# Unnormalised attention rows, double-buffered queries and keys, and inverse sums multiplied in the FFN, in a one-core attention and mixture-of-experts kernel

## The chip, the cores and the metric

The kernel runs on one core of one Trainium2 chip. The metric is the device time of one execution in microseconds (us), and the time before is the median of three runs. The engines are TensorE (PE in the profile, its weight loads PEld), VectorE (DVE), ScalarE (ACT), GpSimd (POOL) and the queue engine SyncE (SP).

## The reference

```python
def attention(q, k, v, tau):           # q, k, v: 4 batches x 8 heads x 576 positions x 64, float32
    scores = matmul(q, k^T) / sqrt(64)
    thresh = max(scores, axis=-1) - tau
    scores = where(scores >= thresh, scores, -1e9)
    attn = exp(scores - max(scores, axis=-1))
    attn = attn / (sum(attn, axis=-1) + 1e-9)
    return matmul(attn, v)

x = attention(...)                      # laid out as 2304 tokens x 512
h = x @ w_in                            # 512 -> 2048
x = (h - tanh(h)) @ w_out               # 2048 -> 512
# top-1 of 8 experts by x @ w_gate; each token through its expert's relu MLP (512 -> 1024 -> 512),
# scaled by its softmax weight and by sigmoid(x @ w_output_gate) of that expert
```

## The kernel before

There are three phases, one after the other: attention, the dense FFN (feed-forward network) with the gate, and the experts. Each engine has its program written out by hand, in order, and semaphores alone tie the engines together; nothing is planned by a scheduler. Matrix products that need full precision are made of "high" and "low" parts: a high part is a value rounded to the engine's fast 32-bit format, and the low part is what is left over.

**Attention.** The 32 heads make 16 pairs, and an iteration (`ITERS` = 8, hardware loop `Fori`) takes two pairs, that is four heads' rows, in `GROUPS` = 9 groups. A group has two score tiles (a = 0 and 1), each 128 query rows by 576 keys, in PSUM as two halves of 288 columns. In eight of the nine groups a tile belongs to one head; in the middle one (g = `NK` = 4) each tile holds the last 64 rows of both heads of a pair, and its score products run over both heads. For a group, in this order of data:

- `scores` (line 620): for each half, the product with the low keys `klo` and the one with the high keys `khi`. The stationary operand `qst` holds high query values in 64 partitions and low ones in the other 64, and `klo` and `khi` hold the same keys in both halves, so every score product uses all 128 rows of the array. That is 4 products per tile, 8 per tile in the middle group.
- DVE takes the row maximum (`row_max`, line 1021) and makes a threshold and an exponent bias in one small instruction (`threshold`, line 1026); ACT takes the exponential (line 891, `prob`); DVE masks and sums (`mask`, line 1032).
- PE transposes `prob` (lines 631 and 639), ACT copies the result out of PSUM (lines 900 and 903). DVE makes the inverse of the row sums (lines 1037 and 1042), PE turns it into a layout along the free dimension with products by the identity (line 645, 642 in the middle group), and it comes out with the tail copy.
- PE multiplies by `v` (`times_v`, line 667), stationary 128 rows by 64 columns, two heads side by side in the array; DVE multiplies by the inverse (`normalise`, lines 1054 and 1060) into `xpair`, which SP stores to `x_dram`.

PE's order in a group is: scores 0, transposes 0 of the group before, scores 1, `times_v` of the group before that, transposes 1, the tail transpose with the inverse's products. Scores of tile a wait until the mask of the same tile a group earlier is done, since the score tile has one buffer. GpSimd loads the high parts of queries and keys (lines 384 and 386), subtracts to get the low ones (lines 395 and 402), and does the same for the FFN weights (`win_lo`, line 430); one buffer per pair, so the loads of an iteration wait for the last scores of the one before. SP loads the raw values, `v` and the raw weights.

**FFN.** Six blocks of 384 tokens, 16 steps f in each. `hidden` (line 718) is 12 products; ACT takes tanh (line 925); DVE takes the difference and splits it (`gelu_free`, lines 1110 to 1115); `down` (line 726) is 9 products of the step f - 2. A block's tokens are loaded twice, raw by SP into `x_lo` and rounded by GpSimd into `x_hi`, and GpSimd subtracts (line 493). In block 0, DVE also makes the low part of `w_out` (line 1104, `split_wout`) ahead of each step's `gelu_free`, from pieces that SP loads (lines 322 and 334).

**Experts.** Tables, scattered rows and expert weights; the change touches only where scratch values of the tables lie.

## Time and profile before

| | |
|---|---|
| median of 3 runs | 1086.04 us (1084.86 to 1089.9) |
| profiled execution: its time, its span | 1092.08 us, 1090.5 us |
| busy, share of the span: PE | 1024.0 us, 94% |
| DVE, ACT, POOL | 553.1 us (51%), 333.8 us (31%), 402.6 us (37%) |
| granted TensorE clock, mean | 0.983 of full speed |
| DMA, mean over the span | 144 GB/s |

The page divides the span into 40 slices. In slices 2 to 12 (attention) both PE and DVE show 9 tenths or more; in the FFN PE alone does; around slice 28 PE falls while the gate's tables are made. An average over the span therefore says little: what a change is worth has to be read in its own stretch. A line of the timeline gives start, duration, engine, source line, instruction, the tile written and read, the shape, and in square brackets the engine's idle time before it and what ended it. "128*128" or "128*64" in a matrix product's row is the part of the array that its stationary operand fills, rows by columns. Rows of matrix products have modelled ends and overlap, so their starts are what counts.

### The profile page before, as it was taken

The numbers are of one execution on the slowest core, as the hardware profiler recorded it, in microseconds if no ns is written. First come the engines' busy times: TensorE is split into PE (matmuls) and PEld (weight loads), VectorE is DVE, ScalarE is ACT, GpSimd is POOL, SyncE is SP. The second block draws the span as 40 slices with busy tenths as digits, with TensorE's granted clock in tenths as the row PEclk, the third lists the DMA queues.
The fourth block names the chain that finished last, engine by engine and source line by source line (L and its number), as shares of the span: only waits on it lengthen the run. The fifth ranks groups of instructions, "written<-read, shape, count | busy, mean of one in ns | idle before, by whom it ended". The sixth has DMA issues, their size and how long they took to land.

```text
span 1090.5 us, 21877 instructions
## 1 busy us (share of the span) xinstructions
PE 1024.0 (94%) x6809; PEld 879.8 (81%) x6810; DVE 553.1 (51%) x1423; ACT 333.8 (31%) x621; POOL 402.6 (37%) x410
## 2 busy tenths in 40 slices
PE   3999999999999999999999999998399999999894
PEld 3788888888888989989898898997288888888783
DVE  3899999999985543434334434343323222232221
ACT  2666666666661111121111111212022222222120
POOL 5546354454622010120200301004576665757540
PEclk9999999999999999999999999999599999999998
DMA  7675656567425250030300300005698778787510
GB/s 220 188 239 150 204 177 208 163 200 222 147 51 147 68 145 1 21 67 1 87 0 0 87 0 29 1 1 200 204 412 308 250 240 275 247 263 241 192 69 19
DMA packets 60929, 156.53 MB, mean 144 GB/s; under 512 B 10590, under 2 KB 22878, under 8 KB 56800
## 3 DMA queue, kind: packets, MB, share of 16 engines
q1 hardware_dynamic: 34688, 74.51, 22.0%
q0 software_dynamic: 23184, 76.05, 21.6%
q10 hardware_dynamic: 3024, 5.53, 1.6%
q8 instruction: 21, 0.34, 0.1%
q14 instruction: 12, 0.10, 0.0%
HBM read 139.78 MB, written 17.59 MB: 144 GB/s over the span
## 4 chain that ended last, share of the span: by engine, by line
PE 75%; DVE 12%; DMA 5%; issue 3%; POOL 1%; POOLq 1%; ACT 0%; SPq 0%; DVEq 0%
PE psum L718 18%; PE psum L726 17%; PE psum L860 10%; PE psum L840 9%; PE psum L620 7%; PE psum L667 5%; DVE rowmax_sb L1021 4%; DVE prob L1032 4%; PE psum L631 4%; DMA w_sb<-w_experts 2%; PE psum L645 1%; PE psum L771 1%; PE psum L850 1%; DVE thr L1026 1%; DMA out<-y_out,y_tok 1%
## 5 line engine op out<-in xcount | busy, mean ns | idle before, releaser
L543 POOL TENSOR_TENSOR w_sb<-w_raw,w_sb 128x1024 f32 (+1 forms) x64 | 150.8, 2386 | 90.7 <-DMA w_sb<-w_experts 90.7
L1110 DVE TENSOR_TENSOR g<-psum,tanh 128x384 f32<-128x384 f32 x96 | 53.4, 557 | 231.3 <-ACT tanh L925 231.2
L891 ACT ACTIVATE prob<-psum,thr 128x576 f32<-128x576 f32 x144 | 106.8, 742 | 127.2 <-DVE thr L1026 127.2
L925 ACT ACTIVATE tanh<-psum 128x384 f32<-128x384 f32 x96 | 47.2, 492 | 292.4 <-PE psum L718 292.4
L718 PE MATMUL psum<-x_hi,win_hi 128*128 128x384 f32 x384 | 132.5, 345 | 1.3 <-DVE g L1110 1.3
L718 PE MATMUL psum<-x_hi,win_lo 128*128 128x384 f32 x384 | 129.2, 336 | 0.0
L718 PE MATMUL psum<-x_lo,win_hi 128*128 128x384 f32 x384 | 128.9, 336 | 0.0
L620 PE MATMUL psum<-klo,qst 128*128 128x288 f32 x320 | 104.8, 344 | 25.3 <-POOLq L462 15.7
L519 POOL DMA_INDIRECT routed<-rows,slot x18 | 19.2, 1066 | 294.4 <-DVE slot L1180 290.8
L840 PE MATMUL psum<-w_sb,xt_hi 128*128 x368 | 119.3, 405 | 2.8 <-DVE xt_lo L1256 2.3
L860 PE MATMUL psum<-w_sb,ht_hi 128*128 x368 | 116.6, 398 | 4.5 <-DVE ht_lo L1262 4.0
L1021 DVE TENSOR_REDUCE rowmax_sb<-psum 128x1 f32<-128x576 f32 x144 | 108.7, 755 | 23.7 <-PE psum L620 23.7
L1032 DVE SCALAR_TENSOR_TENSOR prob<-psum,thr,prob 128x576 f32<-128x576 f32 x144 | 116.5, 809 | 0.4
L726 PE MATMUL psum<-wout_hi,g_lo 128*128 128x512 f32 x288 | 114.0, 396 | 0.0
L726 PE MATMUL psum<-wout_lo,g_hi 128*128 128x512 f32 x288 | 113.6, 394 | 0.0
L726 PE MATMUL psum<-wout_hi,g_hi 128*128 128x512 f32 x288 | 112.6, 391 | 0.9 <-DVE g_lo L1115 0.6
L620 PEld LDWEIGHTS psum<-klo,qst 128*128 128x128 f32 x320 | 61.7, 193 | 40.1 <-DVE prob L1032 17.8
L631 PE MATMUL psum<-ident,prob 128*128 128x128 f32 x576 | 91.6, 282 | 0.3 <-ACT probt L900 0.3
L620 PE MATMUL psum<-khi,qst 128*128 128x288 f32 x320 | 90.9, 300 | 0.0
L840 PEld LDWEIGHTS psum<-w_sb,xt_hi 128*128 128x128 f32 x368 | 68.6, 191 | 18.7 <-issue 3.7
L860 PEld LDWEIGHTS psum<-w_sb,ht_hi 128*128 128x128 f32 x368 | 68.2, 190 | 18.5 <-issue 5.2
L667 PE MATMUL psum<-probt,vm 128*64 128x128 f32 (+1 forms) x1280 | 80.6, 269 | 0.5 <-ACT tailt L903 0.5
(149 smaller groups left out, 1806.5 us busy)
## 6 DMA issues: line engine op xcount, KB each, us to landing
w_raw<-w_experts SPq DMA_DIRECT2D x64, 512.0 KB, 4.8
w_sb<-w_experts POOLq DMA_DIRECT2D x32, 1024.0 KB, 9.4
raw<-qk SPq DMA_DIRECT2D x16, 640.0 KB, 5.1
khi<-qk POOLq DMA_DIRECT2D x16, 640.0 KB, 5.3
qst<-qk POOLq DMA_DIRECT2D x16, 576.0 KB, 4.4
xr<-routed ACTq DMA_DIRECT2D x21, 257.0 KB, 5.2
raw<-qk SPq DMA_DIRECT2D x16, 288.0 KB, 4.2
x_t<-xpair SPq DMA_DIRECT2D x16, 288.0 KB, 2.2
```

The costliest lines, as they stand in the source:

```text
L543: pool.tensor_tensor(w_sb[:, columns(o + EW, CH)], raw_part[:, n * CH:n * CH + CH], w_sb[:, columns(o, CH)], ALU.subtract).then_inc(wlo_re ...
L620: last = pe.matmul(score[a][:, half, :], q_stationary(s, h, t), k[:, h, o:o + HALF], start=j == 0, stop=j == len(terms) - 1)
L631: last = pe.transpose(pt[a][:, k * P:k * P + P], prob[g % 3][:, o + k * P:o + k * P + P], ident[:, :])
L667: last = pe.matmul(ot[a * HD:a * HD + HD, out_at:out_at + width], st, mv, start=k == 0, stop=k == NK)
L718: last = pe.matmul(hps[f % 2], w[:, o:o + P], x[:, c, :], start=c == 0 and n == 0, stop=c == DC - 1 and n == 2)
L726: last = pe.matmul(yps[j], g[f % 4][:, t], w[:, f * D:f * D + D], start=f == 0 and n == 0, stop=f == FC - 1 and n == 2)
L840: last = pe.matmul(h3[b], x[:, c * P:c * P + P], w_sb[:, bass.ds(o + lo, BANK)], start=c == 0 and n == 0, stop=c == DC - 1 and n == 2)
L860: last = pe.matmul(y3, h[:, f * P:f * P + P], w_sb[:, bass.ds(o + lo, D)], start=f == 0 and n == 0, stop=f == EC - 1 and n == 2)
L891: act.activation(two(prob[g % 3][:, a * SEQ:a * SEQ + SEQ]), score[a], ACT.Exp, bias=thr[:, a, 1:2], scale=SCALE).then_inc(exp_ready, 1)
L1021: dve.tensor_reduce(rowmax_sb[:, a:a + 1], score[a], AX.XY, ALU.max).then_inc(max_ready, 1)
L1032: dve.scalar_tensor_tensor(tile, score[a], thr[:, a, 0:1], tile, ALU.is_ge, ALU.mult, accum_out=rowsum[:, a, 0:1]).then_inc(prob_ready, 1)
L1110: dve.tensor_tensor(g_sb[f % 2][:, :], hps[f % 2], tanh_sb[f % 2][:, :], ALU.subtract).then_inc(g_ready, 1)
```

## The change

- `klo` is packed: head 0 of a pair in partitions 0 to 63, head 1 in 64 to 127. In the eight ordinary groups the product with the low keys takes the 64 partitions of one head (64 rows of the array); the one with the high keys keeps 128. In the middle group a block-diagonal stationary `qtail` takes both heads' low products in one, 6 products per tile.
- Queries are scaled by 1/8 when they are split, so the exponent bias is the negated maximum itself, and one `tensor_reduce` makes both thresholds of a group. ACT no longer waits for the threshold.
- The inverse sums leave the group: row sums of an iteration are gathered, turned once per iteration by one transpose, inverted, and stored to a DRAM array `inverse`. `normalise`, the inverse's products and `rowsum_eps` are gone; ACT copies the unnormalised product out (`copy_out`).
- PE's order in a group becomes scores 0, scores 1, all 9 transposes of the group before, `times_v` of the one before that. `prob` and `probt` have two buffers instead of three.
- `qst`, `khi` and `klo` have two buffers per pair; GpSimd loads and splits them an iteration ahead of their use; the hardware loops of attention hold two iterations each.
- In the FFN, SP loads a token block and its inverses (broadcast over 64 partitions); GpSimd multiplies, ACT rounds the high part (GpSimd in block 0), GpSimd subtracts. In block 0 `gelu_free` comes ahead of `split_wout`; the first two pieces of `w_out` are loaded before attention ends.

The diff, cut to its core:

```diff
+        klo = [[sb1(f"klo{b}{s}", [P, KW], f32r) for s in range(2)] for b in range(2)]
+        khi = [[sb1(f"khi{b}{s}", [P, 2, KW], f32r) for s in range(2)] for b in range(2)]
+        raw = [sb1(f"raw{s}", [P, SEQ + KW]) for s in range(2)]
+        qtail = [[sb1(f"qtail{b}{s}", [P, 2 * TAIL], f32r) for s in range(2)] for b in range(2)]
+        qst = [[sb1(f"qst{b}{s}", [P, 2 * SEQ + TAIL], f32r) for s in range(2)] for b in range(2)]
...
+        def q_low(b, s, a):
+            return qst[b][s][low_rows(a), a * (SEQ + TAIL):a * (SEQ + TAIL) + SEQ]
 
...
-        def load_x(engine, into, k, loaded):
...
+        def load_x(engine, k):
+
+            s = k % 2
             for n in range(2):
                 t = k % 3 * TB + n * (TB // 2)
-                engine.dma_start(into[:, :, n * (TB // 2):(n + 1) * (TB // 2)],
-                                 x_dram[k // 3 * 2 + t // SEQ].rearrange("c p n -> p c n")[:, :, t % SEQ:t % SEQ + TB // 2]).then_inc(loaded, 16)
+                batch, at, into = k // 3 * 2 + t // SEQ, slice(t % SEQ, t % SEQ + TB // 2), slice(n * (TB // 2), (n + 1) * (TB // 2))
+                engine.dma_start(x_lo[s].bitcast(f32)[:, :, into],
+                                 x_dram[batch].rearrange("c p n -> p c n")[:, :, at]).then_inc(x_loaded[s], 16)
+                for a in range(2):
+                    engine.dma_start(x_hi[s].bitcast(f32)[a * HD:a * HD + HD, :, into],
+                                     inverse_dram[batch, :, a, at].unsqueeze(0).to_broadcast([HD, DC, TB // 2])).then_inc(x_loaded[s], 16)
+
+        X_HIGH = (7, 9, 11, 13)
...
+                    if s == 1 and not more:
+                        sp.wait_ge(scores_ready, TILES * ITERS)
+                        for f in range(2):
+                            sp.dma_start(wout_raw[f], w_out[:, f * D:f * D + D]).then_inc(woutraw_loaded[f], 16)
...
+                sp.wait_ge(rinv_ready, it + 1)
+                for s in range(2):
+                    o = s * 2 * (NK + 1)
+                    sp.dma_start(inverses[2 * it + s][:, 0:NK * P].rearrange("a (g n) -> g a n", n=P), rinv[o:o + 2 * NK, :]).then_inc(rinv_stored, 16)
+                    sp.dma_start(inverses[2 * it + s][:, NK * P:SEQ], rinv[2 * NK + s:2 * NK + s + 1, :].rearrange("p (a n) -> p a n", a=2)).then_inc(rinv_stored, 16)
...
+                pool.dma_start(klo[b][s][:, :], qk_packed[p][:, SEQ:]).then_inc(qkhi_loaded[s], 16)
+                pool.dma_start(by_head(qst[b][s]), qk[p][:, 0:2 * SEQ].rearrange("d (a n) -> d a n", a=2)).then_inc(qkhi_loaded[s], 16)
+                pool.dma_start(khi[b][s][:, :, :], qk[p][:, 2 * SEQ:].rearrange("d (a n) -> d a n", n=KW)).then_inc(qkhi_loaded[s], 16)
...
+            def split_qk(it, s, b):
+
+                pool.wait_ge(raw_loaded[s], 16 * it + 16)
+                pool.wait_ge(qkhi_loaded[s], QK_PARTS * it + QK_PARTS)
+                pool.tensor_tensor(klo[b][s][:, :], raw[s][:, SEQ:], klo[b][s][:, :], ALU.subtract).then_inc(qklo_ready[s], 1)
+                pool.wait_ge(qklo_ready[s], 2 * it + 1)
+                n = 4 * it + 2 * s - 2
...
+                    if a == 1:
+                        pool.wait_ge(qlow_ready, n + 1)
+                    pool.tensor_tensor(q_low(b, s, a), raw[s][low_rows(a), 0:SEQ], q_low(b, s, a), ALU.subtract).then_inc(qlow_ready, 1)
...
+                pool.tensor_scalar(by_head(qst[b][s]), by_head(qst[b][s]), SCALE, None, ALU.mult).then_inc(qklo_ready[s], 1)
...
+            def next_iteration(it, b):
+
+                load_qk_hi(it + 1, 0, b)
                 load_w_hi(it)
-                split_qk(it, 1)
+                load_qk_hi(it + 1, 1, b)
                 for s in range(2):
                     split_win(it, s)
-
...
+            def prepare_x(k):
+
+                s = k % 2
+                pool.wait_ge(x_loaded[s], 16 * X_PARTS * (k // 2 + 1))
                 for c in range(DC):
-                    last = pool.tensor_tensor(x_lo[k % 2][:, c, :], x_lo[k % 2][:, c, :], x_hi[k % 2][:, c, :], ALU.subtract)
-                last.then_inc(x_split, 1)
+                    n = DC * k + c
+                    x = win_raw[c % 2][:, 0:TB] if k == 0 else x_sb[c % 2][:, :]
+                    wait(pool, x_split, n - 1)
+                    pool.tensor_tensor(x, x_lo[s].bitcast(f32)[:, c, :], x_hi[s].bitcast(f32)[:, c, :], ALU.mult).then_inc(x_scaled, 1)
+                    if k == 0:
+                        pool.wait_ge(x_scaled, n + 1)
+                        pool.tensor_copy(x_hi[s][:, c, :], x).then_inc(xhi_ready, 1)
+                    pool.wait_ge(xhi_ready, n + 1)
...
                 heads = [0, 1] if head is None else [head]
                 for half in range(2):
                     o = half * HALF + (TAIL if a == 0 else 0)
-                    terms = [(h, k) for h in heads for k in (klo[s], khi[s])]
-                    for j, (h, k) in enumerate(terms):
-                        last = pe.matmul(score[a][:, half, :], q_stationary(s, h, t), k[:, h, o:o + HALF],
-                                         start=j == 0, stop=j == len(terms) - 1)
+                    if head is None:
+                        pe.matmul(score[a][:, half, :], qtail[b][s][:, :], klo[b][s][:, o:o + HALF], start=True, stop=False)
+                    else:
+                        of_head = slice(head * HD, head * HD + HD)
+                        pe.matmul(score[a][:, half, :], q_stationary(b, s, head, t)[of_head, :], klo[b][s][of_head, o:o + HALF],
+                                  start=True, stop=False)
+                    for h in heads:
+                        last = pe.matmul(score[a][:, half, :], q_stationary(b, s, h, t), khi[b][s][:, h, o:o + HALF],
+                                         start=False, stop=h == heads[-1])
+                if (g, a) == SUMS_AT and not (isinstance(it, int) and it == 0):
+                    pe.wait_ge(eps_ready, it)
+                    last = pe.transpose(turned_sums, sum_eps[:, :], ident[:, :])
                 last.then_inc(scores_ready, 1)
 
...
-            def transposes_tail(it, g):
...
-                        last = pe.matmul(tl[a * HD:a * HD + HD, P:2 * P], rinv[:, a:a + 1].to_broadcast([P, HD]), ident[:, :], start=True, stop=True)
-                last.then_inc(transposed, 1)
-
...
-                r = g % 3
-                pe.wait_ge(copied, 3 * G + 3)
-                wait(pe, norm_ready, G)
+                pe.wait_ge(copied, 2 * G + 2)
...
-            def group(it, g, start):
-
-                scores(it, g, 0)
+            def group(it, g, b, start=False):
+
+                scores(it, g, 0, b)
+                scores(it, g, 1, b)
                 if g >= 1 or not start:
-                    transposes(*before(it, g, 1), 0)
-                scores(it, g, 1)
+                    transposes(*before(it, g, 1), 0, (b + g + 1) % 2)
+                    transposes(*before(it, g, 1), 1, (b + g + 1) % 2)
                 if g >= 2 or not start:
-                    times_v(*before(it, g, 2))
...
+                act.wait_ge(max_ready, n + 1)
+                wait(act, transposed, 2 * (GROUPS * it + g - 1))
+                act.activation(two(prob[r][:, a * SEQ:a * SEQ + SEQ]), score[a], ACT.Exp,
+                               bias=negmax[:, a, 0:1]).then_inc(exp_ready, 1)
...
+            def copy_out(it, g):
+
...
+                    s, t = (0, g) if g < NK else (1, g - NK - 1)
+                    last = act.activation(xpair[s][:, t * P:t * P + P], ot[:, 0:P], ACT.Copy)
+                else:
+                    for s in range(2):
+                        last = act.activation(xpair[s][:, NK * P:SEQ], ot[:, s * TAIL:s * TAIL + TAIL], ACT.Copy)
+                last.then_inc(out_copied, 1)
+
...
+            def x_high(k, s, c):
+
+                act.wait_ge(x_scaled, DC * k + c + 1)
+                act.activation(x_hi[s][:, c, :], x_sb[c % 2][:, :], ACT.Copy).then_inc(xhi_ready, 1)
...
-            def normalise(it, g):
-
-                r = g % 3
-                dve.wait_ge(pv_ready, GROUPS * it + g + 1)
-                if g == 0:
-                    wait(dve, x_stored[0], 16 * it)
-                if g == NK:
-                    wait(dve, x_stored[1], 16 * it)
-                if g != NK:
-                    s, t = (0, g) if g < NK else (1, g - NK - 1)
-                    last = dve.tensor_tensor(xpair[s][:, t * P:t * P + P], ot[:, 0:P], tailt[r][:, P:2 * P], ALU.mult)
-                else:
-                    for s in range(2):
-                        for a in range(2):
-                            h = slice(a * HD, a * HD + HD)
-                            o = (1 + s) * P + a * TAIL
-                            last = dve.tensor_tensor(xpair[s][h, NK * P:SEQ], ot[h, s * TAIL:s * TAIL + TAIL],
-                                                     tailt[r][h, o:o + TAIL], ALU.mult)
-                last.then_inc(norm_ready, 1)
...
+                dve.tensor_reduce(negmax[:, a, 0:1], score[a], AX.XY, ALU.max, negate=True).then_inc(max_ready, 1)
...
+                dve.tensor_reduce(thr[:, :], negmax[:, :, :], AX.X, ALU.add, negate=True).then_inc(thr_ready, 1)
...
+            def inverses(it):
+
+                wait(dve, rinv_stored, 64 * it)
+                dve.reciprocal(rinv[0:TILES, :], turned_sums[0:TILES, :]).then_inc(rinv_ready, 1)
+
...
+                    gelu_free(k, f)
                     if start:
                         split_wout(f)
-                    gelu_free(k, f)
```

## Rows read from the trace of the kernel before

**Rows 1.** Busy us by stretch: PE, PEld, DVE, ACT, POOL (instructions); clock, DMA share, GB/s.
```profile
40.00:320.00 280.00, 272.54 (x2899) 227.91 (x2900) 262.11 (x748) 180.06 (x329) 138.45 (x186) 1.00 0.59 180
340.00:745.00 405.00, 404.39 (x2130) 365.56 (x2129) 165.73 (x405) 64.36 (x131) 42.30 (x47) 1.00 0.14 38
```
**Rows 2.** Waits of PE in 40 to 320 us: total, times, longest.
```profile
PE psum L620 <- DVE prob L1032: 6.5, 15, 0.9
```
**Rows 3.** Timeline of DVE: row maximum of the middle group, five iterations apart.
```profile
75.53 0.76 DVE L1021 TENSOR_REDUCE rowmax_sb<-psum 128x1 f32<-128x576 f32 x1 [0.76 <-PE psum L620]
...
266.72 0.76 DVE L1021 TENSOR_REDUCE rowmax_sb<-psum 128x1 f32<-128x576 f32 x1 [0.74 <-PE psum L620]
```
**Rows 4.** Timeline of PE and PEld through one ordinary group of attention.
```profile
129.97 0.19 PEld L620 LDWEIGHTS psum<-klo,qst 128*128 128x128 f32 x1 [0.17 <-issue]
129.97 0.40 PE L620 MATMUL psum<-klo,qst 128*128 128x288 f32 x1
130.21 0.29 PE L620 MATMUL psum<-khi,qst 128*128 128x288 f32 x1
...
130.47 0.30 PE L620 MATMUL psum<-khi,qst 128*128 128x288 f32 x1
130.60 0.60 PE L631 MATMUL psum<-ident,prob 128*128 128x128 f32 x4
...
131.44 0.29 PE L620 MATMUL psum<-khi,qst 128*128 128x288 f32 x1
131.66 0.85 PEld L667 LDWEIGHTS psum<-probt,vm 128*64 128x64 f32 x16 [0.17 <-issue]
...
132.91 0.66 PE L631 MATMUL psum<-ident,prob 128*128 128x128 f32 x4
133.40 0.27 PE L639 MATMUL psum<-ident,prob 128*128 128x128 f32 x1
133.60 0.20 PEld L645 LDWEIGHTS psum<-ident,rinv 128*64 128x64 f32 x4 [0.17 <-issue]
133.60 0.44 PE L645 MATMUL psum<-ident,rinv 128*64 128x128 f32 x4
133.97 0.19 PEld L620 LDWEIGHTS psum<-klo,qst 128*128 128x128 f32 x1 [0.17 <-issue]
```
**Rows 5.** Timeline of PE: the same place after the middle group, inverse in 128*128.
```profile
312.10 0.27 PE L639 MATMUL psum<-ident,prob 128*128 128x128 f32 x1
...
312.21 0.38 PE L642 MATMUL psum<-ident,rinv 128*128 128x128 f32 x2
```
**Rows 6.** Timeline of DVE in the group of rows 4.
```profile
130.80 0.76 DVE L1021 TENSOR_REDUCE rowmax_sb<-psum 128x1 f32<-128x576 f32 x1 [0.23 <-PE psum L620]
131.48 0.15 DVE L1037 TENSOR_REDUCE rowsum_eps<-rowsum 128x2 f32<-128x4 f32 x1
...
132.82 0.81 DVE L1032 SCALAR_TENSOR_TENSOR prob<-psum,thr,prob 128x576 f32<-128x576 f32 x1
```
**Rows 7.** Groups by line, GpSimd: count, busy us, mean ns, idle time ahead, releasers.
```profile
L395 POOL TENSOR_TENSOR qst<-raw,qst 64x288 fp32r<-64x288 f32 x64 | 50.5, 814 | 82.0 <-DMA khi<-qk 82.0
L402 POOL TENSOR_TENSOR klo<-raw,khi 128x320 fp32r<-128x320 f32 x60 | 50.3, 870 | 1.2
...
L384 POOL DMA_DIRECT2D qst<-qk x16 | 11.8, 735 | 59.1 <-PE psum L620 56.5 <-issue 1.2 <-POOLq L1331 0.8
```
**Rows 8.** Timeline of the start: GpSimd's first split, PE's first product.
```profile
10.91 4.33 POOL L395 TENSOR_TENSOR qst<-raw,qst 64x288 fp32r<-64x288 f32 x4 [5.35 <-DMA khi<-qk]
...
15.67 0.61 PE L620 MATMUL psum<-klo,qst 128*128 128x288 f32 x1 [15.67 <-POOLq L462]
```
**Rows 9.** Timeline of the FFN's first steps.
```profile
335.64 0.44 PE L718 MATMUL psum<-x_hi,win_hi 128*128 128x384 f32 x1 [1.28 <-DVE g L1110]
...
342.05 0.69 DVE L1104 TENSOR_TENSOR wout_lo<-rows,wout_hi 128x512 fp32r<-128x512 f32 x1 [3.42 <-DMA rows<-w_out]
...
346.22 0.39 PE L726 MATMUL psum<-wout_hi,g_hi 128*128 128x512 f32 x1
```

More of the change, by code:

```diff
@@ L47, in build @@
     ITERS = PAIRS // 2
+    assert ITERS % 2 == 0 and qk_packed.shape[2] == SEQ + KW
     GROUPS = 2 * NK + 1
@@ L142, in build @@
         x_lo.append(sb2("x_lo1", [P, DC, TB], f32r))
+        x_sb = [sb2(f"x_sb{n}", [P, TB]) for n in range(2)]
         tanh_sb = [sb2(f"tanh{s}", [P, TB]) for s in range(2)]
@@ new lines, in group @@
+            def group(it, g, b, start=False):
+                exponentials(it, g, 0, (b + g) % 2)
+                exponentials(it, g, 1, (b + g) % 2)
+                if g >= 1 or not start:
+                    copies(*before(it, g, 1), (b + g + 1) % 2)
+                if g >= 2 or not start:
+                    copy_out(*before(it, g, 2))
+            act.wait_ge(qkhi_loaded[0], QK_PARTS)
+            act.activation(by_head(qst[0][0]), by_head(qst[0][0]), ACT.Copy, scale=SCALE).then_inc(q_scaled, 1)
@@ L921, in tanh @@
+            for g in range(GROUPS):
+                group(ITERS - 1, g, 1)
+            copies(ITERS - 1, GROUPS - 1, (ITERS * GROUPS - 1) % 2)
+            copy_out(ITERS - 1, GROUPS - 2)
+            copy_out(ITERS - 1, GROUPS - 1)
+            act.wait_ge(rinv_ready, ITERS)
             def tanh(k, f):
@@ L1064, in group @@
-            def group(it, g, start):
-                old = g >= 1 or not start
-                row_max(it, g, 0)
-                if old:
-                    sum_eps(*before(it, g, 1))
-                threshold(it, g, 0)
-                if old:
-                    inverse(*before(it, g, 1))
-                row_max(it, g, 1)
-                threshold(it, g, 1)
-                mask(it, g, 0)
-                if g >= 2 or not start:
-                    normalise(*before(it, g, 2))
-                mask(it, g, 1)
@@ new lines, in threshold, with mask @@
+            def threshold(it, g):
+                dve.wait_ge(max_ready, TILES * it + 2 * g + 2)
+                dve.tensor_reduce(thr[:, :], negmax[:, :, :], AX.X, ALU.add, negate=True).then_inc(thr_ready, 1)
+            def mask(it, g, a, r):
+                n = TILES * it + 2 * g + a
+                dve.wait_ge(exp_ready, n + 1)
+                if a == 0:
+                    dve.wait_ge(thr_ready, GROUPS * it + g + 1)
+                tile = two(prob[r][:, a * SEQ:a * SEQ + SEQ])
+                dve.scalar_tensor_tensor(tile, score[a], thr[:, a:a + 1], tile,
+                                         ALU.is_ge, ALU.mult, accum_out=rowsum[:, columns(n, 1)]).then_inc(prob_ready, 1)
@@ new lines, in add_eps, with group @@
+            def add_eps(it):
+                dve.wait_ge(prob_ready, TILES * it + TILES)
+                dve.tensor_scalar(sum_eps[:, 0:TILES], rowsum[:, columns(TILES * it, TILES)], EPS, None, ALU.add).then_inc(eps_ready, 1)
+            def inverses(it):
+                wait(dve, rinv_stored, 64 * it)
+                dve.reciprocal(rinv[0:TILES, :], turned_sums[0:TILES, :]).then_inc(rinv_ready, 1)
+            def group(it, g, b, start=False):
+                if g == 1 and not start:
+                    add_eps(it - 1)
+                if (g, 0) == SUMS_AT and not start:
+                    dve.wait_ge(scores_ready, scores_seen(it, g, 0))
+                    inverses(it - 1)
+                row_max(it, g, 0)
+                row_max(it, g, 1)
+                threshold(it, g)
+                mask(it, g, 0, (b + g) % 2)
+                mask(it, g, 1, (b + g) % 2)
@@ L1093, in _ @@
-            normalise(ITERS - 1, GROUPS - 2)
-            normalise(ITERS - 1, GROUPS - 1)
-            dve.wait_ge(norm_ready, GROUPS * ITERS)
+                    group(2 * j + 1, g, 1)
+                for g in range(GROUPS):
+                    group(2 * j + 2, g, 0)
+            for g in range(GROUPS):
+                group(ITERS - 1, g, 1)
+            add_eps(ITERS - 1)
+            dve.wait_ge(scores_ready, TILES * ITERS + 1)
+            inverses(ITERS - 1)
+            dve.wait_ge(out_copied, GROUPS * ITERS)
```

384 lines of the change are left out of this document (185 added, 199 removed).

## The prediction

> **What bounds the kernel now.** I read the busy times by stretch first. In attention PE is busy 272.5 of 280 us and DVE 262.1; in the FFN PE is busy 404.4 of 405 us and nothing else comes near [rows 1]. So the FFN can't be shortened by anything that this change does, and only attention, its start and its end can move. Two engines near full in attention leave open which of them sets the pace. The waits answer it: in 280 us PE waits for the masks of DVE 6.5 us in all [rows 2]; DVE's row maxima wait for PE's scores in the group that I follow [rows 6]. PE is the bound, by little.
>
> The row maximum of the middle group comes at 75.53 us and, five iterations later, at 266.72 us [rows 3]: 191.19 / 5 = 38.24 us an iteration, 4.25 us for each of 9 groups, 306 us for 8 iterations.
>
> An ordinary group of PE lasts from 129.97 to 133.97 us, 4.00 us without a wait for another engine [rows 4]. The eight score products and the first four transposes take 1.69 us (to 131.66), `times_v` 1.25 (to 132.91), four transposes 0.49 (to 133.40), the tail transpose 0.20, the inverse's products 0.37. Within a run of like products a score product starts 0.13 us after the one before (130.47 to 130.60) and a transpose 0.11 us. Four times in the group the weight loads idle 0.17 us, and each time the shape changes between 128*128 and 128*64. It isn't the semaphores: the inverse's products follow the tail transpose with no wait between, and start 0.20 us after it as 128*64 [rows 4], but 0.11 us after it in the middle group, where they are 128*128 [rows 5]. So a change of shape delays what follows: the product after it starts 0.22 us after a 288-column one (131.44 to 131.66) in place of 0.13, so 0.09 more, and the second product starts 0.24 us after the first (129.97 to 130.21), 0.11 more, since the first one's weights hadn't been loaded ahead.
>
> **The change, part by part.**
>
> *Score products.* This is the part that decides. In the eight ordinary groups the low product now has 64 rows by 128 columns, the high one 128 by 128, and the order stays low, high, low, high in each tile. With scores 1 behind scores 0, that is 7 changes of shape inside 8 products, and one ahead of them, which the change from 128*64 gave before. No row shows a change in the number of rows, only one in columns. Bounds from the nearest rows: 0 (like products, 0.13 us apart [rows 4]), and 0.09 + 0.11 = 0.20 us for each (the 128*64 rows, where the array is emptied and the load then lies bare). A gain is excluded: the columns streamed stay 288, and high and low products need the same rows, so nothing can run side by side. I take the upper one, 0.20: the only change of shape that the trace has behaves so, and both are the same sort of thing, a partition of the array that a product in flight still uses. Keep 0 for the range.
>
> The Trainium skill bears on this: TensorEngine Tiling (Array Packing), section Tiling Modes, Key Properties, says that going over to another tiling mode, and not only to another tile, drains the engine, and it counts 64x128 among the modes. The trace agrees for 128*64 (0.20 us for 0.11 [rows 4, 5]); that 64*128 counts as well no row here shows. By the rule alone my value stands; by like products only, the first rival does.
>
> So an ordinary group of PE becomes: 7 spacings of 0.13 + 0.20 = 0.33 us, 2.31; the last product's bare load and stream 0.11 + 0.13 = 0.24; nine transposes at 0.11, 0.99; the change to 128*64, 0.09; `times_v` 1.25 with the change out of it. Sum 4.88 us. The inverse's products and their two changes (0.20 - 0.11 + 0.37 = 0.46 us) are gone in that sum. The middle group has no 64-row product: 12 score products, 0.11 + 12 x 0.13 = 1.67, and the same rest, 4.00 us. One iteration is 8 x 4.88 + 4.00 = 43.04 us, 4.80 more than 38.24; eight give +38.4 us.
>
> *DVE and ACT.* DVE loses `normalise`, the small sum and inverse, and one threshold. From [rows 6]: an instruction that waits for nothing starts 0.68 us after a maximum; then come the second maximum, 0.76, a threshold of 0.15 and two masks of 0.81: 3.2 us, with handoffs some 3.3. PE waits for it nowhere: counted from the start of scores 1, these are there after 4 x 0.33 + 0.2 = 1.5 us, the first mask ends at 3.3 and the second at 4.1; the next scores 0 begin at 4.88 - 1.32 = 3.56, the next scores 1 at 4.88. ACT gains the copy out of 128 columns, and queues it behind the copies of the next group; PE needs it one group later. Nothing of this is on the path, so it gives nothing.
>
> *GpSimd and the queues in attention.* Per iteration: low keys 2 x 2 x 0.87 us, low queries 4 x 2 x 0.81, the unchanged four of `win_lo` at no more than the same 0.81, 13.2 us together [rows 7]. Scaling of 1152 columns twice is not shown; between next to nothing and the rate of L402 (0.87 / 320 x 1152 = 3.1 us each) I take the latter, 6.3. Four small copies, at most 0.81 each: 3.3. Eight issues at 0.74: 5.9. That is some 29 us of 43, an iteration ahead of need, so hidden; the cover is gone only if an iteration falls under 29 us. Nor does the double buffering give anything: PE waits for masks alone [rows 2], never for keys.
>
> *Start and end.* GpSimd's first split takes 4.33 us from 10.91 us, and PE starts at 15.67 [rows 8]. Now ACT scales and DVE subtracts, one pass of 1152 columns and two of 576 (0.81 each by L1032 [rows 6]; ACT's I put at twice that, 1.6): start at about 10.9 + 1.6 + 1.6 = 14.1, so -1.6 us, with bounds 0 and -3. At the end the last tail transpose and its copy no longer lie between the last two `times_v`; gain up to one `times_v`, 1.25 us [rows 4], loss up to the same for the transpose of the sums: I count 0.
>
> *FFN.* PE's stall of 1.28 us at 335.64 goes, since `gelu_free` no longer stands behind the split that waits for `w_out`. What is late next is the third piece: it landed at 342.05 us with the product at 346.22 needing it [rows 9], 3.5 us to spare after its own 0.69. Ahead of it SP now has four stores of inverses and four more loads: 8 issues at no more than the 0.74 us of [rows 7], 5.9 us; with a product due 1.28 us sooner that is at most 3.7 us of stall, at least none. Net I take 0, between -1.3 and +2.4. Then each block has eight GpSimd passes for four, and four ACT passes. PE idles 0.6 us in the 405 us of the FFN with the four passes there [rows 1], so four more cost at most as much: +0.3. The cover: loads go out behind step 3 of 16, GpSimd multiplies a chunk, and ACT asks for the first at step 8, five steps of 405 / 96 = 4.2 us later; if it were lost, ACT stands and with it tanh and PE, 4.2 us for each step of delay in each of five blocks.
>
> *Sum:* 38.4 - 1.6 + 0 + 0 + 0.3 = +37.1 us on the profiled execution's 1092.08, which lies 6.0 us above the median of 1086.04. Against the median: 1123 us. A change price of 0.17 to 0.23 us moves it by 7 x 64 x 0.03 = 13 us either way: 1110 to 1137.
>
> **Rivals.**
>
> *A. A change in rows costs nothing.* Then PE needs 0.11 + 8 x 0.13 + 0.99 + 0.09 + 1.25 = 3.48 us for an ordinary group, and DVE's 3.3 us chain, whose second mask releases the next scores 1, ends near 3.5 too. Iteration 8 x 3.5 + 4.0 = 32.0, so -6.2 x 8 = -50 us, and with start and FFN -51: 1035 us, faster. For it: no row shows a cost for a row shape, and every other part of the change is sound by the rows. Against: the only sort of change shown costs 0.20 us at every one of the four places [rows 4]. GpSimd's 29 us would still fit, with 3 to spare.
>
> *B. Only part is paid*, for instance only on the way to fewer rows (4 of 8), or without the bare load (0.09 to 0.11 each). An ordinary group is then 3.48 + 7 x 0.1 = 4.18 us, an iteration 37.4, -0.8 x 8 = -6, with start -8: 1078. No change at all (within 0.5%, 5.4 us) needs a price of 0.10 to 0.13 us; that band is narrow.
>
> *C. A holds, and supply becomes the bound:* loads of an iteration wait for the scores of the one before last, and GpSimd's 29 us, with landings that it waits for between, fill 36 us. Then 8 x (36 - 38.24) = -18, 1067 us. Against it: splits are an iteration ahead.
>
> **How the numbers follow.** Full price 0.54, A 0.29, B 0.13 (0.06 of it in the band of no change), C 0.04. Within 0.5% is about what a measurement of this kernel can tell from no change. Faster: A, C and the rest of B, 0.40; same 0.06; slower 0.54. The likeliest time is 1123 us, its own range 1110 to 1137. The range over the cases has to reach A: 1030 to 1137.
>
> **What would show it.** Right: in an ordinary group the score products of 64 rows and of 128 rows start about 0.33 us apart, weight loads idle ahead of each, a group lasts near 4.9 us and the middle one is the shorter; DVE waits over 1 us a group for scores. Wrong: score products 0.13 us apart as now, groups near 3.5 us, PE then waiting for the second mask (A); an iteration with a stall of PE on GpSimd's split (C). The FFN's start should lose its 1.28 us stall and show a wait for `w_out` at the third step, if anywhere.

## The result and the profile after

The changed kernel takes 1131.64 us, median of 4 runs (1129.13 to 1133.21), beside 1086.24 us of the kernel before on the same chip (4 runs, 1084.86 to 1089.9): ratio 1.0386, 95% interval 1.0358 to 1.0413. It is slower. The execution that was profiled took 1129.13 us with a span of 1127.5, 37.0 us more than the span before.

The busy times by stretch, columns as in [rows 1]; the second stretch is the FFN, which begins later now:

```profile
40.00:320.00 280.00, 279.36 (x2343) 208.12 (x2337) 198.38 (x423) 159.56 (x301) 158.82 (x162) 1.00 0.51 165
400.00:780.00 380.00, 378.93 (x1996) 342.37 (x1994) 172.51 (x378) 69.72 (x145) 52.38 (x51) 1.00 0.13 36
```

Three things are to be seen in the first line. PE is busy all of the 280 us, where it had 7.5 us to spare in [rows 1]. It does fewer instructions in them (2343 for 2899). Part of that is only that fewer iterations pass in 280 us now; per iteration PE does 360 for 396 and DVE 65 for 102, while ACT and GpSimd do about as many as before. So PE and DVE have less to do, and the stage takes longer. DVE has gone from 94% busy to 71%, so the work that the change takes off it was taken off an engine that now waits. Waits in the stretch (total, times, longest):

```profile
DVE negmax L1102 <- PE psum L680: 64.6, 93, 1.0
DVE rinv L1130 <- PE psum L684: 6.6, 6, 1.1
PEld psum L677 <- DVE prob L1119: 8.8, 45, 0.3
```

PE itself waits for no other engine in these 280 us; [rows 2] had 6.5 us. The last row is of weight loads that begin behind a mask. It is some 0.2 us each time, and 0.17 us of that stands ahead of every change from 128*64 in [rows 4] without any mask. So the masks come just in time, and PE is slow at its own work. One ordinary group, from the first score product to the next group's first (timeline of PE, PEld and DVE; start, duration, engine, line, instruction):

```profile
150.38 0.18 PEld L677 LDWEIGHTS psum<-klo,qst 64*128 64x128 f32 x1 [0.17 <-DVE prob L1119]
150.38 0.40 PE L677 MATMUL psum<-klo,qst 64*128 64x288 f32 x1
150.71 0.19 PEld L680 LDWEIGHTS psum<-khi,qst 128*128 128x128 f32 x1
150.71 0.40 PE L680 MATMUL psum<-khi,qst 128*128 128x288 f32 x1
151.04 0.39 PE L677 MATMUL psum<-klo,qst 64*128 64x288 f32 x1
151.36 0.40 PE L680 MATMUL psum<-khi,qst 128*128 128x288 f32 x1
...
151.80 0.76 DVE L1102 TENSOR_REDUCE negmax<-psum 128x1 f32<-128x576 f32 x1 [0.89 <-PE psum L680]
...
152.91 1.14 PE L694 MATMUL psum<-ident,prob 128*128 128x128 f32 x9
153.11 0.76 DVE L1102 TENSOR_REDUCE negmax<-psum 128x1 f32<-128x576 f32 x1 [0.55 <-PE psum L680]
...
153.98 1.09 PE L712 MATMUL psum<-probt,vm 128*64 128x128 f32 x16
...
155.22 0.39 PE L677 MATMUL psum<-klo,qst 64*128 64x288 f32 x1
```

The group lasts 4.84 us, against 4.00 in [rows 4], although the inverse's products are gone from it. The score products start 0.33 us apart, all eight of them; in [rows 4] it was 0.13 between like products. The PEld rows say how: the load of a product's weights begins at the product's own start (150.71 and 150.71), where a like product's load lies under the product before (a row of it stands in the second experiment). The nine transposes (0.11 us apart) and `times_v` cost what they cost before.

Two rows give the iteration, the once-an-iteration inverse of the row sums on DVE, with five such rows between them:

```profile
75.48 0.94 DVE L1130 RECIPROCAL rinv<-psum 18x128 f32<-18x128 f32 x1 [1.10 <-PE psum L684]
...
333.98 0.95 DVE L1130 RECIPROCAL rinv<-psum 18x128 f32<-18x128 f32 x1 [1.02 <-PE psum L684]
```

(333.98 - 75.48) / 6 = 43.08 us, against 38.24 from [rows 3].

**Where the 37.0 us of the profiles lie.** The instructions of one line give landmarks (count, duration in ns as shortest, median and longest, first and last start, shape): the FFN's first product, and the experts' first and last. Before, after, and the changed kernel in a later profile:

```profile
L718 PE MATMUL psum<-x_hi,win_hi x384: 333/334/440, 329.9 to 749.4; 128*128 128x384 f32 x192
L829 PE MATMUL psum<-ident,xr x92: 270/272/476, 778.7 to 1052.1; 128*128 128x128 f32 x92
L860 PE MATMUL psum<-w_sb,ht_lo x184: 388/389/628, 799.5 to 1077.7; 128*128 x184
```
```profile
L768 PE MATMUL psum<-x_hi,win_hi x384: 333/334/440, 370.2 to 790.3; 128*128 128x384 f32 x192
L879 PE MATMUL psum<-ident,xr x92: 270/272/475, 819.6 to 1088.3; 128*128 128x128 f32 x92
L910 PE MATMUL psum<-w_sb,ht_lo x184: 388/389/398, 841.1 to 1113.8; 128*128 x184
```
```profile
L768 PE MATMUL psum<-x_hi,win_hi x384: 333/334/522, 370.5 to 793.3; 128*128 128x384 f32 x192
L879 PE MATMUL psum<-ident,xr x92: 270/272/475, 822.4 to 1097.3; 128*128 128x128 f32 x92
L910 PE MATMUL psum<-w_sb,ht_lo x184: 388/389/632, 844.6 to 1122.9; 128*128 x184
```

The FFN starts 40.3 us later (370.2 for 329.9). From there to the experts 0.6 us are added (449.4 for 448.8). The experts, of which the change moves only where tables lie, took 299.0 us in the profile of before, 294.2 in the one of after and 300.5 in the same kernel's later one. They vary by some 6 us from one execution to the next, and so the two spans lie only 37.0 us apart, while the medians differ by 45.4 or, in the later runs, 42.0. Ahead of the experts the change adds 40.3 + 0.6 = 41 us in this pair of profiles. In the later profile it is 43.7, as the FFN took 451.9 us there; the section on the prediction says why.

### The profile page after: what moved, and what is told of

Same layout as the page of the kernel before. It is cut to its first block, busy times and chain, and to the rows that moved or that the text cites. A ratio compares the mean times of both kernels' runs of the same rounds, so it can differ in the third digit from the quotient of the medians.

```text
span 1127.5 us, 20881 instructions
## 1 busy us (share of the span) xinstructions
PE 1069.4 (95%) x6513; PEld 885.2 (79%) x6514; DVE 528.5 (47%) x1129; ACT 342.5 (30%) x650; POOL 447.9 (40%) x412
## 4 chain that ended last, share of the span: by engine, by line
PE 90%; DVE 3%; DMA 3%; SPq 1%; issue 1%; ACT 1%; POOL 0%; DVEq 0%; POOLq 0%
PE psum L768 17%; PE psum L776 16%; PE psum L910 11%; PE psum L890 11%; PE psum L680 8%; PE psum L677 8%; PE psum L712 7%; PE psum L694 6%; PE psum L900 2%; PE psum L821 1%; PE psum L879 1%; DMA khi<-qk 1%; PE psum L813 1%; DMA routed<-pad_rows 1%; DMA rows<-w_out 1%
## 5 line engine op out<-in xcount | busy, mean ns | idle before, releaser
L941 ACT ACTIVATE prob<-psum,negmax 128x576 f32<-128x576 f32 x144 | 106.1, 743 | 156.7 <-DVE negmax L1102 140.8
L1102 DVE TENSOR_REDUCE negmax<-psum 128x1 f32<-128x576 f32 x144 | 107.9, 752 | 88.8 <-PE psum L680 88.4
L677 PE MATMUL psum<-klo,qst 64*128 64x288 f32 x256 | 103.5, 404 | 18.0 <-DVEq L1154 15.3
L680 PE MATMUL psum<-khi,qst 128*128 128x288 f32 x320 | 117.7, 386 | 0.0
L1119 DVE SCALAR_TENSOR_TENSOR prob<-psum,thr,prob 128x576 f32<-128x576 f32 x144 | 112.0, 816 | 9.6 <-ACT prob L941 1.4
L677 PEld LDWEIGHTS psum<-klo,qst 64*128 64x128 f32 x256 | 48.0, 188 | 56.9 <-issue 18.7
L680 PEld LDWEIGHTS psum<-khi,qst 128*128 128x128 f32 x320 | 59.1, 190 | 37.6 <-issue 3.0
L547 POOL TENSOR_TENSOR x_lo<-x_sb,x_hi 128x384 fp32r<-128x384 f32 x20 | 20.1, 1007 | 170.9 <-ACT x_hi L1027 170.9
L950 ACT ACTIVATE probt<-psum 128x512 f32<-128x512 f32 (+1 forms) x144 | 85.4, 650 | 0.2
L694 PE MATMUL psum<-ident,prob 128*128 128x128 f32 x648 | 84.6, 277 | 0.0
```

The lines of the kernel that those rows point to most:

```text
L677: pe.matmul(score[a][:, half, :], q_stationary(b, s, head, t)[of_head, :], klo[b][s][of_head, o:o + HALF], start=True, stop=False)
L680: last = pe.matmul(score[a][:, half, :], q_stationary(b, s, h, t), khi[b][s][:, h, o:o + HALF], start=False, stop=h == heads[-1])
L694: last = pe.transpose(pt_all[:, at:at + P], prob[r][:, o:o + P], ident[:, :])
L941: act.activation(two(prob[r][:, a * SEQ:a * SEQ + SEQ]), score[a], ACT.Exp, bias=negmax[:, a, 0:1]).then_inc(exp_ready, 1)
L950: act.activation(probt[r][:, UNIT[u]], pt_all[:, UNIT[u]], ACT.Copy).then_inc(copied, 1)
L1102: dve.tensor_reduce(negmax[:, a, 0:1], score[a], AX.XY, ALU.max, negate=True).then_inc(max_ready, 1)
```

## The experiments

**The changed kernel again**, unaltered, with more runs.

> The changed kernel once more, unaltered, with more runs beside the kernel before. Its profiled execution was 37.0 us above that of before, the medians 45.4 us apart. If the eight microseconds between the two are spread from one execution to the next, the medians here lie 35 to 45 us apart and the groups of the profile cost what they cost before (ordinary group 4.84 us). If they are a cost of the change that the one profile missed, the difference stays at 45 us or more and the new profile's span is longer.

Measured: 1132.69 us (5 runs, 1128.92 to 1138.2) beside 1090.71 for before (9 runs), ratio 1.037 [1.0351, 1.0389], 42.0 us. The iteration is 43.1 us again. The new profile's span is 9.1 us longer than the first one's (1136.6 us): 6.3 of it lie in the experts, 2.5 in the FFN, 0.3 ahead of them, by the landmarks above.

**The low product over 128 rows.**

```
-  of_head = slice(head * HD, head * HD + HD)
-  pe.matmul(score[a][:, half, :], q_stationary(b, s, head, t)[of_head, :], klo[b][s][of_head, o:o + HALF],
+  pe.matmul(score[a][:, half, :], q_stationary(b, s, head, t), klo[b][s][:, o:o + HALF],
             start=True, stop=False)
```

> The changed kernel with the low product run over all 128 rows of the array, so that it has the shape of the high product behind it; it adds only the product of the query's low part with the other head's low keys, which is of the order of the rounding. Theory (a change of shape between 64 and 128 rows costs 0.20 us, 7 in each ordinary group): the products of an ordinary group stand 0.13 us apart instead of 0.33, the group falls from 4.84 to about 3.5 us, and the time to 1030 to 1050 us, below the kernel before. Rival one (the order of the products, their waits or their operands cost the time, not the shape): products stay 0.33 us apart and the time stays at 1125 to 1135 us. Rival two (GpSimd's preparation of the next iteration, 36 us of work an iteration, becomes the bound once the products are fast): the iteration stops at 36 us or more with waits of PE on the low keys, and the time at 1067 us or above.

Measured: 1057.36 us (5 runs, 1055.9 to 1058.45), ratio 0.9692 [0.9679, 0.9706]. This one line turns the loss of 42 us into a gain of 33. An ordinary group of its timeline:

```profile
107.14 0.40 PE L676 MATMUL psum<-klo,qst 128*128 128x288 f32 x1
107.24 0.19 PEld L679 LDWEIGHTS psum<-khi,qst 128*128 128x128 f32 x1
107.37 0.30 PE L679 MATMUL psum<-khi,qst 128*128 128x288 f32 x1
107.51 0.29 PE L676 MATMUL psum<-klo,qst 128*128 128x288 f32 x1
107.64 0.29 PE L679 MATMUL psum<-khi,qst 128*128 128x288 f32 x1
```

The products stand 0.13 us apart, the load for the second one begins under the first (107.24), and from one group's `times_v` to the next group's it is 3.55 us (105.89 to 109.44). The extra rows add the query's low part times the other head's low keys to the scores. The theory held, rival one fell. The time is above the 1030 to 1050 that I gave it: the iteration is 34.1 us, not 32.0. Rival two didn't hold as I put it either, since PE's waits in the steady iterations name DVE's masks and never the low keys. The last experiments take that up.

**Both low products first, then both high ones** (the edit in outline).

```
-  for half in range(2):
-      low product of half;  high product of half
+  for part in range(2):
+      for half in range(2):
+          low product of half if part == 0 else high product of half
```

> The changed kernel with the four products of a tile in another order: both low products first, then both high ones. Nothing is left out. Theory (the price is paid for each change of shape): 3 changes are left between the 8 products of a group instead of 7, a group takes 4.84 - 4 x 0.20 = 4.04 us, and 8 x 8 such groups make 1129 - 51 = 1078 us. Rival (the 64-row product itself is slow, whatever stands before it): there are as many such products as before, the group stays at 4.84 us and the time at 1125 to 1135 us.

Measured: 1081.55 us (4 runs, 1078.39 to 1082.26), ratio 0.9914 [0.9898, 0.993]. The timeline groups pairs of like products now:

```profile
153.29 0.53 PE L678 MATMUL psum<-klo,qst 64*128 64x288 f32 x2
153.76 0.53 PE L682 MATMUL psum<-khi,qst 128*128 128x288 f32 x2
154.21 0.53 PE L678 MATMUL psum<-klo,qst 64*128 64x288 f32 x2
154.67 0.53 PE L682 MATMUL psum<-khi,qst 128*128 128x288 f32 x2
```

A pair takes 0.46 us, which is 0.13 for the second of two like products and 0.33 for the change. The iteration falls from 43.1 to 37.3 us: 5.8 / 8 groups / 4 changes = 0.18 us each. PE now waits for masks, 3.3 us in all between 40 and 310 us or some 0.5 an iteration; without that it would be 0.20. The price is paid for each change, and the same products in another order take 0.9% less time than the kernel before.

**The kernel before, with nothing of the change but the 64 rows.**

```
-  last = pe.matmul(score[a][:, half, :], q_stationary(s, h, t), k[:, h, o:o + HALF],
+  rows = slice(0, HD) if j == 0 and head is not None else slice(0, P)
+  last = pe.matmul(score[a][:, half, :], q_stationary(s, h, t)[rows, :], k[rows, h, o:o + HALF],
```

> The kernel before with one thing of the change alone: in the ordinary groups the low product of each half uses 64 rows of the array and not 128; it leaves out the product of the query's low part with the high keys that stood in the other 64 rows. The queries are still normalised, nothing is double-buffered, GpSimd has no new work. Theory (0.20 us for each change of shape, 7 more in each ordinary group): 1.2 to 1.4 us more on each of 64 groups, +77 to +90 us, so 1160 to 1180 us. Rival (the loss of the changed kernel lies in its order, its waits or GpSimd's new work): no difference, 1080 to 1092 us.

Measured: 1175.82 us (4 runs, 1174.85 to 1177.8), ratio 1.0777 [1.0757, 1.0797], +85 us. The low product leaves out the query's low part times the low keys here, which stood in the other 64 rows; the product with the high keys, which the expectation names, stays whole. The FFN starts at 413.4 us where it did at 329.9: 83.5 / 64 groups / 7 changes = 0.19 us each.

```profile
155.23 0.40 PE L621 MATMUL psum<-klo,qst 64*128 64x288 f32 x1
155.56 0.40 PE L621 MATMUL psum<-khi,qst 128*128 128x288 f32 x1
155.89 0.39 PE L621 MATMUL psum<-klo,qst 64*128 64x288 f32 x1
156.21 0.40 PE L621 MATMUL psum<-khi,qst 128*128 128x288 f32 x1
156.45 0.60 PE L632 MATMUL psum<-ident,prob 128*128 128x128 f32 x4
```

The loss needs nothing else of the change.

**All score products of the ordinary groups on 64 rows.**

```
+  rows = slice(0, P) if head is None else slice(head * HD, head * HD + HD)
-  last = pe.matmul(score[a][:, half, :], q_stationary(b, s, h, t), khi[b][s][:, h, o:o + HALF],
+  last = pe.matmul(score[a][:, half, :], q_stationary(b, s, h, t)[rows, :], khi[b][s][rows, h, o:o + HALF],
```

> The changed kernel with the high products of the ordinary groups on 64 rows as well, so that all 8 products of a group have the same shape; it leaves out the product of the query's low part with the high keys in the other 64 rows. Theory (the change of shape costs, not the shape): products stand 0.13 us apart, one change of 0.20 us is left behind them (the transposes have 128 rows), a group takes 3.5 + 0.2 = 3.7 us, an iteration 34 to 36 us, and the time is 1055 to 1075 us. Rival (a product with 64 rows is slow in itself): products 0.2 us apart or more, since all eight have that shape now, and 1130 us or above.

Measured: 1063.1 us (2 runs, 1061.14 to 1065.07), ratio 0.9775 [0.9741, 0.9809]. This kernel leaves out the query's low part times the high keys, which the scores need, so it is a test of the time alone and no replacement.

```profile
152.58 0.40 PE L677 MATMUL psum<-klo,qst 64*128 64x288 f32 x1
152.82 0.29 PE L681 MATMUL psum<-khi,qst 64*128 64x288 f32 x1
152.95 0.29 PE L677 MATMUL psum<-klo,qst 64*128 64x288 f32 x1
153.09 0.29 PE L681 MATMUL psum<-khi,qst 64*128 64x288 f32 x1
```

0.13 us apart: a product of 64 rows isn't slow. Only the step between the shapes is. The iteration is 34.8 us, within the 34 to 36 expected.

**What bounds the kernel once the change of shape is gone.** In the kernel with 128 rows everywhere PE's waits name two things. The waits of PE between 40 and 292 us in a second profile of it (total, times, longest):

```profile
PE psum L676 <- DVE prob L1118: 5.1, 6, 0.9
PE psum L711 <- DMA vt<-v_tail: 4.7, 1, 4.7
```

Each of the six waits is one iteration's, in the group where DVE inverts the turned sums. The timeline of PE and DVE there, in the first profile:

```profile
95.91 0.95 DVE L1129 RECIPROCAL rinv<-psum 18x128 f32<-18x128 f32 x1 [0.49 <-PE psum L683]
96.78 1.34 DVE L1101 TENSOR_REDUCE negmax<-psum 128x1 f32<-128x576 f32 x2
...
99.42 0.40 PE L676 MATMUL psum<-klo,qst 128*128 128x288 f32 x1 [0.89 <-DVE prob L1118]
```

The inverse stands ahead of the row maxima, these and the masks come 0.9 us late, and the next scores wait for the mask. In the changed kernel the same inverse (0.94 us) cost 0.2 us at most, since DVE stood waiting for scores anyway: behind it the weight loads idle 0.35 us ahead of the next scores where it is 0.17 in other groups. So I took the inverse before the turning, on 18 columns:

```
-  dve.tensor_scalar(sum_eps[...], rowsum[...], EPS, None, ALU.add).then_inc(eps_ready, 1)
+  dve.tensor_scalar(sum_eps[...], rowsum[...], EPS, None, ALU.add).then_inc(eps_step, 1)
+  dve.wait_ge(eps_step, it + 1)
+  dve.reciprocal(sum_eps[:, 0:TILES], sum_eps[:, 0:TILES]).then_inc(eps_ready, 1)
...
-  dve.reciprocal(rinv[0:TILES, :], turned_sums[0:TILES, :]).then_inc(rinv_ready, 1)
+  dve.tensor_copy(rinv[0:TILES, :], turned_sums[0:TILES, :]).then_inc(rinv_ready, 1)
```

> The changed kernel with the low product over all 128 rows once more, beside the next one on the same chip: 1055 to 1059 us.

> The same, with the inverse of the row sums taken before they are turned (18 columns on 128 partitions) and not after (128 columns on 18), so that VectorE only copies what was turned. Theory (with fast products the bound is the loop of row maxima, exponentials, masks and the next scores, in which the inverse of 0.95 us stands once an iteration and PE then waits 0.89 us for a mask): some 0.17 us more at the sums, 0.95 - 0.2 less in the loop, so 0.6 to 0.8 us less on 7 iterations and as much at the end of attention: 4 to 6 us below the kernel without it, 1050 to 1054 us. Rival (PE sets the pace as before, or GpSimd's preparation does): no difference, within 1.5 us.

Measured: 1055.51 us (6 runs, 1054.11 to 1062.87) without the edit and 1054.18 (6 runs, 1049.74 to 1061.37) with it, ratios 0.9705 [0.9683, 0.9726] and 0.9706 [0.9671, 0.974]. By the times alone this says nothing: both kernels spread by 9 to 12 us, more than is asked for. The profiles settle it. An iteration is 33.45 to 33.48 us for 34.06 to 34.11, the FFN starts at 293.0 for 296.9, and DVE's row reads

```profile
130.10 0.28 DVE L1132 COPY rinv<-psum 18x128 f32<-18x128 f32 x1 [0.41 <-PE psum L684]
```

So the loop through DVE does set the pace in this one group of each iteration, and the inverse in it cost 0.6 us; my estimate from the mask wait, 0.6 to 0.8, was right at its lower end.

The second wait is of another sort, 4.7 us for the tail columns of the values, once, in the second iteration. SyncE had asked for them at 58.04 us, right behind a load of keys at 56.90 for which it had to wait until GpSimd had scaled the last queries that it prepares in the first iteration (53.61 to 56.74). That is rival C's mechanism, once and not in every iteration. SyncE's two loops over the pairs become one (in outline):

```
   for s in range(2):
       ...                            # the pair's next w_in columns and keys
-  for s in range(2):
       ...                            # the pair's next values, then its result stored
```

> The kernel with the inverse ahead of the turning once more, beside the next one on the same chip: 1050 to 1055 us. Its second iteration is 39.3 us long where the others have 33.5, with one wait of PE of 4.7 us for the tail columns of the values.

> The same with SyncE's loop merged: it asks for the next pair's values and stores a pair's result right behind that pair's keys, where it first asked for both pairs' keys and waited for GpSimd's second preparation. Nothing is left out. Theory (with fast products GpSimd's preparation is late once, in the first iteration: SyncE stands behind it at 56.9 us and the values land at 63.4): PE's wait goes, the second iteration falls from 39.3 to 33.5 us, the time by 4.7 to 5.9 us, to 1045 to 1050 us. Rival (the values are late since the transfers fill the queues, whatever the order of asking): the wait stays at 3 us or more, and the time within 1.5 us.

Measured: 1054.54 us (6 runs, 1052.28 to 1057.76) without the edit and 1052.36 (6 runs, 1048.37 to 1055.09) with it, ratios 0.9683 [0.9657, 0.9709] and 0.9666 [0.9636, 0.9695]. The wait of 4.7 us was only 2.2 us in this second profile of the kernel without the edit, so less was to be had than I expected. It is gone with the edit, where SyncE asks for these values at 48.54 us and not at 56.88; PE's waits between 40 and 290 us:

```profile
PE psum L676 <- DVE prob L1118: 3.4, 9, 1.5
PE psum L711 <- ACT xpair L960: 0.5, 1, 0.5
```

The second iteration is 35.0 us, though, and not the 33.5 that I expected (34.4 without the edit in this pair of profiles), and the FFN starts at 289.2 us for 291.1. The two intervals overlap. So in this pair of profiles the late values were a matter of SyncE's order, but the time is not down by the 4.7 us or more that I expected, and that the edit shortens the kernel isn't shown. This is the fastest of the kernels run, 36 us below the kernel before.

## Why the prediction was right, point by point

**Score products.** The step that decided was right: the change of rows costs what the change of columns does. Forecast 0.33 us between products, a group of 4.88 us and an iteration of 43.04; measured 0.33, 4.84 and 43.08. Two small misses cancel in the iteration: ordinary groups are mostly 4.84, and the one with the turning of the sums, which I had left out, is 5.13 (160.06 to 165.19). The middle one is 4.01 for 4.00 (170.03 to 174.04). The bounds from the nearest rows, 0 and 0.20, were both real cases: 0 is what like products pay, whatever their rows, and 0.18 to 0.20 what each change pays in three kernels. That it would be the upper one I took by likeness to the change of columns, at a chance of 0.54; only the runs decided it. Rival A's condition was false, and rival B's too, as both directions of the change cost 0.33 us. The Trainium skill's rule (TensorEngine Tiling (Array Packing), section Tiling Modes, Key Properties), that another tiling mode drains the engine and another tile alone doesn't, agrees with these runs: 64*128 pays as a mode of its own, which [rows 4, 5] couldn't show, while in the kernel with 64 rows everywhere the step from one half of the rows to the other adds nothing (six steps in 0.75 us, 156.62 to 157.37). The runs show the price, not the draining itself.

**DVE, ACT, GpSimd.** Nothing gained by DVE's lost work, as forecast: it waits 0.89 and 0.55 us for the scores of a group. GpSimd's scaling of 1152 columns, where I took 3.1 us from the rate of L402, reads in the groups by line (count, busy us, mean ns, idle before)

```profile
L451 POOL TENSOR_SCALAR qst<-qst 128x1152 fp32r<-128x1152 f32 x15 | 46.9, 3123 | 2.9 <-issue 1.8 <-POOL qst L447 1.2
```

and its supply is hidden in the changed kernel.

**Start.** Forecast -1.6 us, measured -0.4 against [rows 8]. The timeline of ACT, DVE and PE:

```profile
12.39 1.17 ACT L976 ACTIVATE qst<-qst 128x1152 fp32r<-128x1152 f32 x1 [10.12 <-DMA khi<-qk]
...
13.58 1.54 DVE L1151 SCALAR_TENSOR_TENSOR qst<-raw,qst 64x576 fp32r<-64x576 f32 x2 [0.29 <-ACT qst L976]
...
15.28 0.58 PE L677 MATMUL psum<-klo,qst 64*128 64x288 f32 x1 [15.28 <-DVEq L1154]
```

The two passes cost less than I put (1.17 for 1.6 and 1.54 for 1.6), but the keys landed at 12.39 us, not at the 10.91 of [rows 8]. The term was mis-sized by the landing. In the later profile they landed at 11.75 us and PE started at 14.64, so the landing varies; it is late in both, and why wasn't tried.

**Iterations, start and end together.** From PE's first product to the FFN's first it is 354.9 us for 314.2. Eight iterations account for 8 x (43.08 - 38.24) = 38.7 of the 40.7 more. Of the other 2 us the first groups have a part: there the products stand 0.54 us apart until 32 us, so that each change costs more than later.

**FFN.** Net forecast 0 at its start and +0.3 behind; measured +0.6 in all, and +3.1 in the later profile. The 1.28 us stall of [rows 9] went and a wait for `w_out`, the next thing late, took its place, as I had put it: 2.4 us in two waits in the one profile (below), the longest 1.6; 3.3 in the other, the longest 2.5; both within the bound of 3.7. The waits of PE over the span:

```profile
PE psum L776 <- DVE wout_lo L1178: 2.4, 2, 1.6
```

What the sum did not have is what came behind the longer wait. The busy times by stretch, columns as in [rows 1], of the later profile:

```profile
390.00:392.00 2.00, 2.00 (x7) 1.61 (x7) 1.82 (x4) 0.00 (x0) 0.00 (x0) 0.53 0.49 126
```

After PE had stood still for 2.5 us up to 387.92, the granted clock went down to 0.62 and 0.53, near the lower of its two levels (1.2 of 2.4 GHz), between 388 and 392 us. Products of `down` start 0.43 us apart there where it is 0.23 before, and the same products take 1.6 us longer. With 0.9 us more of waiting that is the 2.5 us by which the FFN is longer in the later profile.

**The sum.** +37.1 forecast and +37.0 between the spans is partly luck: the change does 41 to 44 us, and the experts' spread took 5 off in that pair of profiles. Against the median I gave 1123, and the measured one is 8.6 us above. Some 4 to 7 us of this are the terms above (start, first groups, FFN); the rest lies between the medians themselves, 45.4 us apart in the first comparison and 42.0 in the second.

**Rival A's own sum** (1035 us if like products were all there is) was 22 us too low, as the runs with 128 rows show. I had put every ordinary group at 3.5 us. In the first kernel with 128 rows they take 3.55 to 3.77 (3.64 in the mean), which is 1.0 us more over the seven without the sums, and the group with the turned sums takes 4.54, another 1.0; together that is 34.07 us for 32.0. In that last group the inverse accounts for 0.6, as shown. Why groups of 3.55 and of 3.7 us take turns wasn't tried.

## What to carry to other kernels

Before an operand is cut to fewer rows, count how often the array's shape changes between neighbours: a product that is half as high saves no time, and each step between shapes cost 0.18 to 0.20 us here, more than the 288-column product itself (0.13). Either all neighbours get one shape, filling up with rows whose product is negligible or zero, or like shapes are run together. And a change that takes work off a nearly full engine is worth what the fullest one gives back: here the gain was there all along, 33 us, and hidden under the price of one slice. Which parts of the change it comes from wasn't tried one by one; by the prediction's figures the inverse's products and their two changes of shape, 0.46 us in each of 64 ordinary groups, would be 29 us of it.

## What I had not expected of the hardware

The first groups run at a slower pace, although the granted clock reads 1.00 in these stretches: like products start 0.24 us apart at first in the kernel with 128 rows (until about 21 us) and in the kernel before (until about 28 us), and in the changed kernel the alternating ones 0.54 us apart until about 32 us, 17 us after PE's first product. So a change of shape cost 0.30 us there. PE had done no product before these. 288 columns in 0.24 us are 1.2 a ns, the pace of the clock's lower level, and products slow down by about as much where the granted clock does read 0.53, as shown for the FFN. So I take the early products to have run at that level, although the profile's figure doesn't say so; it isn't shown. Why the slow pace lasts longer in the changed kernel wasn't tried.

The experts' stage differs by 6 us between executions of the same kernel (294.2 and 300.5 us), which is more than the last two edits (`inverse_first` and `values_earlier`) are worth; by time alone they could not have been told apart in 6 runs.
